# Products of the packed values with the up weights: one head at a time in fp32 on small tiles of TensorE's array

### What does this kernel compute?

```python
def sm_attn(qq, kk, vv):
    s = scale * np.matmul(qq, kk.transpose(0, 1, 3, 2))
    s = s - np.max(s, axis=-1, keepdims=True)
    a = np.exp(s)
    a = a / (np.sum(a, axis=-1, keepdims=True) + 1e-09)
    return np.matmul(a, vv)
p_packed = sm_attn(p, k, v)              # 4 batches, 8 heads, 32 packed rows, head_dim 64
x = sm_attn(q, p_packed, p_packed)       # 576 tokens a batch; heads side by side: 2304 x 512
...
for e in range(4):                       # experts, F = 1024
    h = np.maximum(x @ w1[e], 0.0)
    out += p[:, e:e + 1] * (h @ w2[e])
...
h = out @ w_in                           # 512 -> 2048
return (h - np.tanh(h)) @ w_out
```

### What does the change do?

`wp` is now formed in every expert group by eight fp32 matmuls for a batch, one a head. Each contracts the 64 rows of one head and has 32 output rows, so it takes a tile of 64 rows x 32 columns of the array; the eight of a batch are each on another tile, and the two key tiles go to different banks. The packed values and the up weights are used raw: the halves of the packed values (`ppt_hi`, `ppt_lo`) and of the up weights of groups 1 to 7 are gone, and with them their ScalarE and VectorE work. Of each expert group one transfer of 1 MB brings the raw up rows and two of 512 KB the down rows. The packed transposes of all four batches are kept. The odd key tile has its heads in the other half of the rows, through `own_head` and `p_diag`. The copies of a result are one full tile of 128 x 512 for a key tile.

```diff
-            def weight_product(s, pair, to):
-                g, hh = pair // 2, pair % 2
-                p_hi, p_lo = ppt_hi[:, s, g, 2 * hh:2 * hh + 2, :], ppt_lo[:, s, g, 2 * hh:2 * hh + 2, :]
-                p_hi, p_lo = p_hi.rearrange("p a m -> p (a m)"), p_lo.rearrange("p a m -> p (a m)")
-                nc.tensor.matmul(to, p_hi, up_hi[0][:, pair, :], start=True, stop=False)
-                nc.tensor.matmul(to, p_hi, up_lo[0][:, pair, :], start=False, stop=False)
-                nc.tensor.matmul(to, p_lo, up_hi[0][:, pair, :], start=False, stop=True).then_inc(w_formed, 1)
-
-            def first_product(b):
-                for pair in range(PAIRS):
-                    if b == 0:
-                        pe.wait_ge(raw_loaded[pair], 16)
-                    mm = nc.tensor.matmul(bank[rows_of(b, pair), WP_BANK[min(b, 1)][pair // 2], :],
-                                          pp_t[b % 2][:, pair, :], raw_rows[:, pair, 0, :], start=True, stop=True)
-                    if pair % 2 == 1:
-                        mm.then_inc(w_formed, 1)
+            def weight_product(par, b, banks):
+                for quarter in range(4):
+                    for g in range(KEY_TILES):
+                        pair = 2 * g + (quarter // 2 ^ b % 2)
+                        rows = head_rows(pair, quarter)
+                        keys = slice(quarter % 2 * PACK, quarter % 2 * PACK + PACK)
+                        mm = nc.tensor.matmul(bank[quarter * PACK:(quarter + 1) * PACK, banks[g], :],
+                                              pp_t[rows, b, pair, keys], raw_up[par][rows, pair, :],
+                                              start=True, stop=True)
+                mm.then_inc(w_formed, 1)
...
+def head_rows(pair, quarter):
+    half = (quarter + pair // 2) % 2
+    return slice(64 * half, 64 * half + 64)
...
+            def load_up(group):
+                if group >= 1:
+                    sp.wait_ge(up_loaded, 16 * group)
+                if group >= 2:
+                    sp.wait_ge(w_formed, product_index(group - 2, BATCH))
+                sp.dma_start(raw_up[group % 2][:],
+                             weights[group, :, :, 0, :].rearrange("r p d -> p r d")).then_inc(up_loaded, 16)
...
             def expert_tile(group, par, b):
...
                 for f in range(SLICES):
-                    for pair in range(PAIRS):
-                        if products and PRODUCT_SLICE[pair] == f:
-                            of_group, s = products
-                            if pair == 1:
-                                pe.wait_ge(h_split, ups + BATCH_UPS - 2)
-                            pe.wait_ge(wp_split, FIRST_PRODUCTS + 2 * product_index(of_group, s, pair) - 2)
-                            pe.wait_ge(row_split, of_group * SLICES + pair + 1)
-                            weight_product(s, pair, bank[:, product_bank(pair), :])
+                    formed = products[PRODUCT_SLICES.index(f)] if products and f in PRODUCT_SLICES else None
+                    if formed:
+                        pe.wait_ge(h_split, ups + BATCH_UPS - 2)
+                        pe.wait_ge(wp_split, KEY_TILES * product_index(*formed))
+                        pe.wait_ge(up_loaded, (formed[0] + 1) * 16)
...
                     for at_bank, column in batch_blocks(b):
                         down(par, f, at_bank, part_hi[f][:, column:column + P], part_lo[f][:, column:column + P])
+                        if formed and at_bank == 0:
+                            weight_product(par if b == 0 else 1 - par, formed[1], WP_LATER_BANKS)
...
-            def later_high(group, s, pair, at_bank):
-                act.wait_ge(w_formed, FIRST_PRODUCTS + product_index(group, s, pair) + 1)
-                for odd in range(2):
-                    product_high(2 * s + odd, pair, at_bank)
+            def product_high(group, b, banks):
+                act.wait_ge(w_formed, product_index(group, b) + 1)
+                for g in range(KEY_TILES):
+                    nc.scalar.activation(wp_hi[b][:, g, :], bank[:, banks[g], :], ACT.Copy).then_inc(wp_high_done, 1)
...
+            def down_high(group, i):
+                act.wait_ge(row_loaded[i], 16 * (group + 1))
+                nc.scalar.activation(down_hi[group % 2][:, 2 * i:2 * i + 2, :], stage[i][:], ACT.Copy).then_inc(row_hi, 2)
```

More of the change, by code:

```diff
@@ L76 @@
 H_BANKS = 3
-PRODUCT_SLICE = (0, 1, 1, 2)
+PRODUCT_SLICES = (0, 2)
 SMALL_H = 2.0 ** -6
@@ L113, in rows_of, with product_index @@
     return slice(64 * half, 64 * half + 64)
[L116 to L122, removed]
+def head_rows(pair, quarter):
+    half = (quarter + pair // 2) % 2
+    return slice(64 * half, 64 * half + 64)
+def product_index(group, batch):
+    return group * BATCH + batch
 def build_program(nc, q_t, k_t, v_s, v_r, p_t, probs, weights, out):
@@ L184, in build_program @@
         a2T = [sb(f"a2T{i}", "x", i * 2 * UT * 4, [P, 2, UT]) for i in range(2)]
[L185 to L190, removed]
+        own_head = sb("own_head", "x", 2 * 2 * UT * 4, [P, 3 * HEAD_DIM])
+        assert 2 * 2 * UT * 4 + 3 * HEAD_DIM * 4 <= scratch
+        pp_t = sb("pp_t", "w1", 0, [P, BATCH, PAIRS, PAIR_KEYS])
+        pp_bytes = BATCH * PAIRS * PAIR_KEYS * 4
+        p_raw = sb("p_raw", "w1", pp_bytes, [P, BATCH * PAIRS, PACK])
         qk = PAIRS * SEQ * 4
         kT = [sb("kT0", "acc", 0, [P, PAIRS, SEQ]), sb("kT1", "x", zone[3], [P, PAIRS, SEQ])]
-        o = 2 * ppt_bytes
+        o = pp_bytes + BATCH * PAIRS * PACK * 4
         qT = [sb("qT0", "acc", qk, [P, PAIRS, SEQ]), sb("qT1", "w1", o, [P, PAIRS, SEQ])]
@@ L209, in build_program @@
         ppb = PAIRS * PAIR_KEYS * 4
[L210 to L214, removed]
+        pp = [sb(f"pp{i}", "hidden", o + i * ppb, [P, 2, P]) for i in range(2)]
+        assert o + 2 * ppb <= (2 * SLICES + 5) * hb
+        raw_up = [sb(f"raw_up{i}", "w0", i * wb, [P, KD, GROUP_F]) for i in range(2)]
         IDLE_BANK = 5
@@ L286, in build_program @@
         row_loaded = [sem(f"row_loaded{i}") for i in range(STAGES)]
-        raw_loaded = [sem(f"raw_loaded{i}") for i in range(SLICES)]
+        up_loaded = sem("up_loaded")
         row_hi = sem("row_hi")
@@ L351, in h_bank @@
             return H_BANK + n % H_BANKS
-        def up_half(group):
-            return group % 2 if group >= MOE_GROUPS else 0
         def weight_products(group, batch):
             if batch == 0:
-                return group, 1
+                return [(group, 2), (group, 3)]
             if batch == 2 and not (isinstance(group, int) and group + 1 == MOE_GROUPS):
[L362 to L366, removed]
+                return [(group + 1, 0), (group + 1, 1)]
+            return []
+        WP_LATER_BANKS = (WP_LATER_BANK, h_bank(BATCH_UPS - H_BANKS))
         def early_turns(group, batch):
@@ L404, in load_q, with load_down @@
                 sp.dma_start(qT[min(b, 1)][:], q_t[b]).then_inc(q_loaded, 16)
+            def load_up(group):
[5 more added lines that the diff above has]
+                             weights[group, :, :, 0, :].rearrange("r p d -> p r d")).then_inc(up_loaded, 16)
+            def load_down(group, i):
+                if group >= 1:
+                    sp.wait_ge(row_split, (group - 1) * SLICES + 2 * (i + 1))
+                sp.dma_start(stage[i][:],
+                             weights[group, 2 * i:2 * i + 2, :, 1, :].rearrange("r p d -> p r d")
+                             ).then_inc(row_loaded[i], 16)
             def load_row(group, row, slot):
@@ L413, in _ @@
             load_q(0)
-            for row in range(2):
-                sp.dma_start(raw_rows[:, row], weights[0, row]).then_inc(raw_loaded[row], 16)
+            load_up(0)
             load_k(1)
-            for row in range(2, SLICES):
-                sp.dma_start(raw_rows[:, row], weights[0, row]).then_inc(raw_loaded[row], 16)
             load_v(1)
+            for i in range(STAGES):
+                load_down(0, i)
             load_q(1)
-            sp.wait_ge(p_ready, 2)
-            for slot in range(STAGES):
-                load_row(1, slot, slot)
             for b in range(2, BATCH):
@@ L427, in _ @@
                 load_q(b)
[L428 to L431, removed]
+                if b == 2:
+                    load_up(1)
+                    for i in range(STAGES):
+                        load_down(1, i)
+            for group in range(2, MOE_GROUPS):
+                load_up(group)
+                for i in range(STAGES):
+                    load_down(group, i)
+            for group in range(MOE_GROUPS, GROUPS):
                 for row in range(SLICES):
@@ L449, in _ @@
                                     pattern=[[-1, P]], channel_multiplier=1).then_inc(ident_ready, 1)
-            for part in (p_diag, ppt_hi, ppt_lo):
-                nc.gpsimd.memset(part[:].bitcast(F32), 0.0).then_inc(zeroed, 1)
+            nc.gpsimd.memset(p_diag[:], 0.0).then_inc(zeroed, 1)
         @block.tensor
@@ L457, in scores1 @@
```

(130 more changed lines are left out.)

57 lines of the change are left out of this document (10 added, 47 removed).

### What did one profiled run look like?

One profiled execution on the slowest core, in us unless ns is written; L12 is line 12 of the kernel. 1 busy time (PEld: TensorE's weight loads), 2 busy tenths in 40 slices (PEclk: granted clock), 3 DMA queues, 4 the chain that ended last, 5 costly groups with the idle time before them and its releaser, 6 DMA issues.

```text
span 1105.7 us, 14766 instructions
## 1 busy us (share of the span) xinstructions
PE 1095.5 (99%) x5775; PEld 940.9 (85%) x5775; DVE 715.8 (65%) x1339; ACT 430.9 (39%) x907; POOL 3.4 (0%) x9
## 2 busy tenths in 40 slices
PE   8999999999999999999999999999999999999998
PEld 5777888898888888988889889888988888898887
DVE  6888665465465456456456464588776867777676
ACT  3333434234143143243243233454534545444353
POOL 1000000000000000000000000000000000000000
PEclk9999999999999999999999999999999999999999
DMA  9430202002002001011010020001000000000111
GB/s 366 147 126 1 77 1 77 1 1 76 2 1 76 1 21 57 2 39 39 2 57 20 1 76 1 1 20 39 20 20 19 20 20 19 19 1 1 58 56 58
DMA packets 11907, 45.27 MB, mean 41 GB/s; under 512 B 1344, under 2 KB 1344, under 8 KB 10432
## 3 DMA queue, kind: packets, MB, share of 16 engines
q1 hardware_dynamic: 11840, 44.34, 11.5%
HBM read 39.62 MB, written 4.72 MB: 40 GB/s over the span
## 4 chain that ended last, share of the span: by engine, by line
PE 98%; DVE 1%; issue 0%; ACT 0%; POOL 0%; POOLq 0%; DVEq 0%
PE bank L619 12%; PE bank L620 12%; PE bank L621 12%; PE bank L605 6%; PE bank L607 6%; PE bank L606 6%; PE bank L728 6%; PE bank L726 6%; PE bank L735 6%; PE bank L727 6%; PE bank L737 6%; PE bank L736 6%; PE bank L539 1%; PE bank L540 1%; PE bank L541 1%; PE bank L495 1%
## 5 line engine op out<-in xcount | busy, mean ns | idle before, releaser
L924 ACT ACTIVATE part_hi<-bank 128x288 fp32r<-128x288 f32 (+1 forms) x280 | 95.3, 361 | 263.4 <-PE bank L607 263.4
L619 PE MATMUL bank<-down_hi,part_hi 128*128 128x512 f32 x504 | 197.0, 391 | 0.0
L621 PE MATMUL bank<-down_hi,part_lo 128*128 128x512 f32 x504 | 196.2, 389 | 0.0
L620 PE MATMUL bank<-down_lo,part_hi 128*128 128x512 f32 x504 | 196.2, 389 | 0.0
L1229 DVE SCALAR_TENSOR_TENSOR part_lo<-bank,part_hi 128x288 fp32r<-128x288 f32 (+1 forms) x280 | 106.1, 395 | 76.3 <-ACT part_hi L924 76.2
L605 PE MATMUL bank<-a_hi,wp_hi 128*128 128x288 f32 (+2 forms) x512 | 152.5, 298 | 0.6 <-DVE a_lo L1081 0.4
L607 PE MATMUL bank<-a_hi,wp_lo 128*128 128x288 f32 (+2 forms) x512 | 151.9, 297 | 0.0
L606 PE MATMUL bank<-a_lo,wp_hi 128*128 128x288 f32 (+2 forms) x512 | 151.7, 296 | 0.0
L1240 DVE SCALAR_TENSOR_TENSOR acc<-bank,pn,acc 128x512 f32<-128x512 f32 x126 | 87.5, 750 | 70.8 <-PE bank L621 70.7
L726 PE MATMUL bank<-x_turned,up_hi 128*128 (+2 forms) x320 | 117.8, 368 | 0.0
L728 PE MATMUL bank<-x_turned,up_lo 128*128 (+2 forms) x320 | 117.6, 368 | 0.0
(11 more groups left out here) (108 smaller groups left out, 1557.0 us busy)
## 6 DMA issues: line engine op xcount, KB each, us to landing
stage<-weights SPq DMA_DIRECT2D x44, 512.0 KB, 3.3
qT<-q_t SPq DMA_DIRECT2D x4, 1152.0 KB, 7.4
vS<-v_s SPq DMA_DIRECT2D x4, 1024.0 KB, 6.2
kT<-k_t SPq DMA_DIRECT2D x3, 1152.0 KB, 7.0
out<-acc SPq DMA_DIRECT2D x3, 1024.0 KB, 4.4
raw_rows<-weights SPq DMA_DIRECT2D x4, 512.0 KB, 12.1
out<-acc SPq DMA_DIRECT2D x6, 256.0 KB, 2.1
kT<-k_t SPq DMA_DIRECT2D x2, 576.0 KB, 4.7
```

The costliest lines, as they stand in the source:

```text
L619: nc.tensor.matmul(to, s_hi, w_hi, start=(f == 0), stop=False)
L620: nc.tensor.matmul(to, s_hi, w_lo, start=False, stop=False)
L621: mm = nc.tensor.matmul(to, s_lo, w_hi, start=False, stop=(f == SLICES - 1))
```

### How fast was the old version?

| | before |
|---|---|
| timed runs, median | 1106.73 us |
| profiled execution, its time | 1107.52 us |
| span of that execution | 1105.7 us |
| TensorE (PE) busy | 1095.5 us, 99% |
| VectorE (DVE) busy | 715.8 us, 65% |
| ScalarE (ACT) busy | 430.9 us, 39% |
| granted TensorE clock | 1.0 |
| lines 539 to 541 (`weight_product`) | 56 matmuls each |
| line 547 (`first_product`) | 32 records for 16 fp32 matmuls |

### Did it help?

The edit hardly moved the run time (-0.38%).

The changed kernel took 1102.78 us (median of 6 runs, 1102.38 to 1103.12), the kernel before 1106.91 us (median of 6, 1106.65 to 1107.47). The ratio is 0.9962, with a 95% interval of 0.995 to 0.9974: faster by 0.4%.

The account below looks back on a forecast made before the run. TensorE, busy 99% of the span, was taken as the bound. Groups 1 to 7 -1.7 us, group 0 -2.1 us and a lighter start of under 1 us summed to about -4.5 us: 1102.2 us, range 1094 to 1122 us.

Parts of the forecast that it names:

- What counts is TensorE's time for the products.: Whole kernel: removing ScalarE and VectorE work (halves of up weights and packed values) buys almost nothing; TensorE's product time decides.
- Eight tiles at once would need one round, 0.85 us.: Each batch product: if all eight tiles stream at once, its eight fp32 matmuls take one round, 0.85 us.
- Four loads took 0.31 us, so the last of 16 would come near 1.0 us.: Each batch product: 16 weight loads must be issued, the last near 1.0 us, somewhat sooner if half-width loads are quicker.
- With the change of tile form ... likeliest 1.3.: Each batch product, with the change of tile form at both ends: 1.1 to 1.5 us, likeliest 1.3 us.
- its rival: Case of only four tiles streaming at once: a batch takes 1.7 us plus 0.25 us of changes of form.
- Groups 1 to 7: -1.7 us.: The 28 batch products of groups 1 to 7: 1.3 us each instead of 1.36 us, -1.7 us in all.
- Group 0: -2.1 us.: The four batch products of group 0: 1.3 us each instead of 1.82 us, -2.1 us in all.
- a lighter start: Start of the kernel: lighter VectorE and ScalarE work may give back under 1 us.
- The way to the other side: Batch products: only four of eight tiles stream at once, two rounds, +16.8 and +0.5 us, 1124 us; slower had chance 0.30.

### Why was the prediction right?

The forecast was 1102.2 us, in a range of 1094 to 1122 us; the kernel took 1102.78 us, against 1106.91 us before. The main cause is that TensorE's time for the products fell: eight fp32 matmuls on eight tiles of 64 x 32 run in one round of 0.85 us. With the changes of tile form a batch costs 1.26 us in an expert group, where its share of the full-array matmuls was 1.36 us, and 1.02 us in group 0, where four fp32 matmuls on tiles of 128 x 64 took 1.82 us. The 28 products of groups 1 to 7 gain 2.9 us (26 of them 0.10 us each, two 0.15 us), and group 0's own four keep 1.5 us; the difference of two lone waits of unknown cause adds 0.15 us. That makes 4.6 us between the two traces (spans 1105.7 and 1101.2 us), and 4.1 us in the medians. The mechanism was foreseen; that the total came within 0.6 us is in part luck, as the steps show.

- **"What counts is TensorE's time for the products."** Right for the halves of the weights, of which the prediction spoke: with 24 copies and 24 subtractions of 128 x 512 put back, in groups 2 to 7 (14 us of VectorE's work), the kernel took 1102.59 us. TensorE is busy 99% of the span before and after.
- **"Eight tiles at once would need one round, 0.85 us."** Right. Eight matmul records start within 0.1 us of the first load, eight more within 0.5 us. With the same eight matmuls on four tiles a product took 1.87 us, not 1.02 us, and the kernel 1128.86 us; with four matmuls on four tiles it still took 1.00 us.
- **Four loads took 0.31 us, so the last of 16 would come near 1.0 us.** This step was wrong. It took the pace of four loads onto two tiles for a pace of issue. It was a wait: two loads started 0.01 us apart, the next two 0.16 us later, together with the first matmuls. On eight tiles 16 loads lay in 0.18 us. With only 256 of the 512 columns formed, a product fell from 1.02 to 0.60 us and the kernel to 1091.9 us, which loads in the lead would not allow. The Trainium skill's page "TensorEngine Tiling (Array Packing)", section "Key Properties", says that different tiles can load weights and multiply in parallel. The trace agrees: eight matmul records on eight tiles start within 0.05 us, and loads onto the other tiles lie between them.
- **"With the change of tile form ... likeliest 1.3."** Near enough: 1.26 us, but no sum gave it. A last load at 1.0 us and a last record of 0.43 us behind it end past 1.4 us; at 1.5 us, the top of the estimate, 28 products would have lost 3.9 us and four won 1.3 us, a slower kernel. The prediction settled below its own pace, loads cost less than it thought, and the changes of form more than the 0.25 us that its rival counts. Measured, a product is 0.85 us of streaming, about 0.1 us of late start, 0.17 us until the next full-array matmul, 0.11 us in the step after it, and some hundredths in wider steps that follow. By this trace the change there and back costs 0.4 us, which is why a round of 0.85 us saves only 0.1 us against 1.36 us. The same section of the Trainium skill's page says that a change of tiling mode drains TensorE. The trace agrees in that each change has a gap: 0.31 us into the product where a plain step is 0.23 us, and 0.17 us out of it.
- **"Groups 1 to 7: -1.7 us."** Under-sized: the 28 products gained 2.9 us, because they cost 1.26 and not 1.3 us. A difference of two near numbers, taken 28 times, is the soft spot of this sum.
- **"Group 0: -2.1 us."** Over-sized. The products got 0.8 us shorter and began 0.1 us later after the matmuls ahead of them, 0.7 us each (seen in batches 1 to 3; batch 0's lies among the waits of the start), but only 1.5 us stayed. The kernel came 0.69 us ahead to its first up product and was 0.11 us ahead four steps later: with all four down rows split in one go of 2.36 us, VectorE was late with the packed values of batch 1, and TensorE waited 0.63 us for them, and later 0.39 us for `a_lo`. The trace shows these waits; no run took them apart. The errors cancel, and that is luck: 1.4 us too little up to the last network (1.2 us of it the products), 0.6 us too much in group 0, and nothing seen of the 0.7 us that the sum gives to a lighter start.
- **The way to the other side** (only four tiles at once, 1124 us) did not come; with all eight matmuls of a batch put on four tiles the kernel took 1128.86 us, which is about its price.
- **What the prediction did not see:** the copies of the results became a condition. All results of a batch now come at one moment. Copied in halves of 64 partitions, as the kernel before did with its pairs, the changed kernel took 1108.02 us, beside 1106.87 us for the kernel before, so no gain was left: the copies on VectorE grow from 1.29 to 2.81 us in front of 2.7 us of sums, the next batch's low halves come late, and TensorE loses 0.3 us 13 times and 1.16 us once. The change avoids it since a batch's product fills all 128 partitions, so that two full-tile copies and two subtractions do. The gain of 4.1 us needs both: TensorE's shorter products and the full-tile copies.

### What carries over to other kernels?

Small fp32 products that lie on different tiles of the array cost one round together in this kernel, so spread them over all tiles and count rounds and changes of form (about 0.4 us for a visit here), not matmuls. When many results are made to come at once, check the engine that copies them: a copy of 64 partitions took as long here as one of 128, and a queue that grew by 1.5 us cost more than the products gained. What counts is where an engine's work stands, not how much it is: 14 us of VectorE's work put back where it had slack cost nothing, 38 us just ahead of a hand-over to TensorE cost 5.2 us.

### What did the runs show that I had not expected?

- 16 weight loads of 64 x 32 onto eight tiles lie in 0.18 us, while four of 128 x 64 onto two tiles take 0.31 us, since the third and fourth, and all later ones, start with a matmul record.
- Four matmuls on four tiles took 1.00 us, eight on eight tiles 1.02 us.
- A copy of 64 partitions x 512 costs ScalarE and VectorE as much as one of 128 partitions (four in 2.42 and 2.81 us, two in 1.09 and 1.29 us), and this alone moved the kernel by 5 us, more than the change itself.
